# The fourth piece of q is scaled on GpSimd instead of VectorE

**Trace summary.** One profiled execution on the slowest core, in us unless ns is written; L12 is line 12 of the kernel. 1 busy time (PEld: TensorE's weight loads), 2 busy tenths in 40 slices (PEclk: granted clock), 3 DMA queues, 4 the chain that ended last, 5 costly groups with the idle time before them and its releaser, 6 DMA issues.

```text
span 602.5 us, 10048 instructions
## 1 busy us (share of the span) xinstructions
PE 511.0 (85%) x3888; PEld 496.4 (82%) x3888; DVE 380.9 (63%) x723; ACT 268.6 (45%) x526; POOL 100.4 (17%) x108
## 2 busy tenths in 40 slices
PE   0009945367999958999999999999999999999998
PEld 0009935356899937999999999999999999999997
DVE  4999999995888675888988775633135123502320
ACT  4935354494333444665776674551136014502320
POOL 2009364001000013117710020411100100010000
PEclk9999996689999967999999999999999999999999
DMA  8991000236966147777998645201000000000001
GB/s 317 350 199 39 1 1 0 82 146 180 244 135 148 52 128 256 244 240 195 278 340 258 236 155 182 79 5 49 28 1 0 14 27 0 1 27 14 1 1 39
DMA packets 63293, 70.73 MB, mean 117 GB/s; under 512 B 34976, under 2 KB 52768, under 8 KB 62736
## 3 DMA queue, kind: packets, MB, share of 16 engines
q1 hardware_dynamic: 57392, 59.87, 34.2%
q0 software_dynamic: 2880, 7.30, 4.1%
q10 hardware_dynamic: 2976, 2.96, 1.4%
HBM read 55.89 MB, written 14.22 MB: 116 GB/s over the span
## 4 chain that ended last, share of the span: by engine, by line
PE 71%; DVE 21%; DMA 4%; issue 3%; ACT 1%; SPq 0%; DVEq 0%; POOL 0%; POOLq 0%
PE twin L1701 30%; PE pair L1791 12%; PE twin L1745 11%; PE bank L1701 5%; DVE arena L925 2%; DVE arena L1021 2%; DVE arena L924 2%; DVE pair L1023 2%; DVE arena L1005 2%; PE bank L1568 1%; DVE arena L946 1%; PE twin L1587 1%; DMA arena<-in_a_im_dram 1%; DVE pair L970 1%; DVE arena L968 1%
## 5 line engine op out<-in xcount | busy, mean ns | idle before, releaser
L1446 DVE TENSOR_TENSOR HF<-arena,twin 128x384 f32<-128x384 f32 x48 | 26.6, 554 | 91.1 <-PE twin L1701 86.7
L884 ACT ACTIVATE arena<-twin 128x384 f32<-128x384 f32 x48 | 23.6, 492 | 134.6 <-PE twin L1701 134.5
L1701 PE MATMUL twin<-XNT,WG 128*128 128x384 f32 x432 | 82.9, 335 | 0.0
L1701 PE MATMUL twin<-XNT,WV 128*128 128x384 f32 x432 | 82.6, 334 | 0.0
L1701 PEld LDWEIGHTS twin<-XNT,WV 128*128 128x128 f32 x432 | 75.6, 188 | 0.0
L1791 PE MATMUL pair<-WO,HT 128*128 128x384 f32 x432 | 75.5, 334 | 0.0
L1701 PEld LDWEIGHTS twin<-XNT,WG 128*128 128x128 f32 x432 | 75.4, 188 | 0.1
L1791 PEld LDWEIGHTS pair<-WO,HT 128*128 128x128 f32 x432 | 74.9, 188 | 0.0
L1745 PE MATMUL twin<-W,HT 128*128 128x384 f32 (+1 forms) x384 | 69.2, 338 | 0.0
L1745 PEld LDWEIGHTS twin<-W,HT 128*128 128x128 f32 (+1 forms) x384 | 66.3, 181 | 0.2
L1493 PE MATMUL bank<-ident,arena 96*104 96x96 f32 x64 | 13.8, 371 | 44.4 <-DMA arena<-in_moe_w_gate_dram 43.5
(11 more groups left out here) (221 smaller groups left out, 952.6 us busy)
## 6 DMA issues: line engine op xcount, KB each, us to landing
S<-in_moe_w_dram SPq DMA_DIRECT2D x32, 768.0 KB, 7.0
kh_scratch<-arena SPq DMA_DIRECT2D x4, 1152.0 KB, 4.2
arena<-kh_scratch SPq DMA_DIRECT2D x6, 576.0 KB, 5.6
arena<-decay_scratch SPq DMA_DIRECT2D x14, 192.0 KB, 5.8
arena<-in_a_re_dram SPq DMA_DIRECT2D x4, 576.0 KB, 7.3
arena<-in_a_im_dram SPq DMA_DIRECT2D x4, 576.0 KB, 8.5
arena<-in_q_dram SPq DMA_DIRECT2D x4, 576.0 KB, 13.5
arena<-in_k_dram SPq DMA_DIRECT2D x4, 576.0 KB, 17.0
```

The source lines that it names most:

```text
L884: act.activation(SG[:, f % 2, :], bank[2 + f % 2][:, 0:TB], ACT.Silu)\
L1446: dve.tensor_tensor(HF[:, f % 2, :], SG[:, f % 2, :], bank[4 + f % 2][:, 0:TB], ALU.mult)\
L1701: last = pe.matmul(to, l, r, start=(n == 0), stop=(n == len(steps) - 1))
```

**Old kernel.**

- median of 3 runs: 604.69 us (604.02 to 607.16)
- profiled execution, its time / its span: 604.29 us / 602.5 us
- granted TensorE clock, mean: 0.963
- TensorE matmul busy: 511.0 us (85%)
- VectorE busy: 380.9 us (63%)
- ScalarE busy: 268.6 us (45%)
- GpSimd busy: 100.4 us (17%)
- chain that ended last: TensorE 71%, VectorE 21%, DMA 4%, issue 3%, ScalarE 1%

**Reference program.**

```python
def _attn_ref(q, k, v, a_re, a_im):            # q, k, v, a: (2, 8, 768, 48), float32
    mag = np.sqrt(a_re * a_re + a_im * a_im)
    scale = np.minimum(mag, 0.999) / (mag + 1e-06)
    a_re_n, a_im_n = (a_re * scale, a_im * scale)
    for t in range(S):
        ar, ai = (a_re_n[:, :, t, :, None], a_im_n[:, :, t, :, None])
        new_re = ar * S_re - ai * S_im
        new_im = ar * S_im + ai * S_re
        kv = np.einsum('bhd,bhe->bhde', k[:, :, t], v[:, :, t])
        S_re, S_im = (new_re + kv, new_im)
        y[:, :, t] = np.einsum('bhd,bhde->bhe', q[:, :, t], S_re)
    return y

def reference(...):
    x = attn_out.transpose(0, 2, 1, 3).reshape(1536, 384)
    x = _moe_ref(x, ...)       # 8 experts, 384 -> 1024 -> 384, relu
    return _moe2_ref(x, ...)   # rms norm, silu(x @ w_gate) * (x @ w_val), @ w_out
```

**Patch.** The loop on GpSimd that multiplies A by q goes over all four pieces instead of three. `scale_q` and its call on VectorE are removed, and with them the semaphore `q_scaled_last`; those who waited for it (`scale_k(3)` on VectorE, and TensorE ahead of its transposes of piece 3) wait for the fourth count of `q_scaled`. The order of all other instructions stays.

```diff
@@ gpsimd
-            for p in range(NPC - 1):
+            for p in range(NPC):
                 rows = slice(p * PS, (p + 1) * PS)
                 pool.wait_ge(qk_loaded[p], 32)
                 pool.wait_ge(s["prefix_done"], PIECE_DONE[p])
@@ vector
-            def scale_q(p):
-
-                dve.wait_ge(qk_loaded[p], 32)
-                dve.tensor_tensor(part(QH, p), part(A, p), both(part(qq, p)), ALU.mult)\
-                   .then_inc(s["q_scaled_last"], 1)
-
             def sharpen(p):
@@
-                if p < NPC - 1:
-                    dve.wait_ge(s["q_scaled"], p + 1)
-                else:
-                    dve.wait_ge(s["q_scaled_last"], 1)
+                dve.wait_ge(s["q_scaled"], p + 1)
@@
             sharpen(0)
             scale_k(0)
-            scale_q(3)
             inv_sum(2)
@@ tensor
-                if g == NG - NG // NPC:
-                    pe.wait_ge(s["q_scaled_last"], 1)
-                elif g % (NG // NPC) == 0:
+                if g % (NG // NPC) == 0:
                     pe.wait_ge(s["q_scaled"], g // (NG // NPC) + 1)
```

More of the change, by code:

```diff
@@ L284, in gated_scan_moe_glu_kernel @@
             inv_summed inv_ready
-            a_scaled prefix_prod prefix_done block_end x_put rest_prod rest_done q_scaled q_scaled_last k_half k_scaled inv_squares q_turned q_evac k_turned k_evac k_evac_late
+            a_scaled prefix_prod prefix_done block_end x_put rest_prod rest_done q_scaled k_half k_scaled inv_squares q_turned q_evac k_turned k_evac k_evac_late
             ends_ready ends_stored min_ready min_turned safe_ready
```

**Effect.** The edit cost 0.54% of the run time.

The changed kernel takes 607.68 us in the median of 5 runs (607.0 to 608.93), the kernel before, beside it, 604.02 us. The ratio is 1.0054 with a 95% interval of 1.0034 to 1.0073: slower by about half a per cent, 3.7 us. The profiled execution has a span of 606.4 us, 3.9 us more.

A forecast was written before the change was run, and what follows sets the result against it. VectorE was taken to bound the stage from the last prefix block to k's transposes, TensorE's products the end elsewhere. -2.47 us of work and +2.4 us of new waiting gave about 0: 604.6 us, range 603.0 to 606.2.

The forecast's parts named there:

- GpSimd runs beside VectorE without stretching it: After the last prefix block: VectorE's block multiply stays 0.95 us beside GpSimd, whose fourth product ends near 112.7 us.
- The 2.47 us taken from VectorE are not won: Before piece 2's sum of squares: VectorE idles for ScalarE's squares until about 115.6 us, +2.4 us waiting against -2.47 us.
- The slower rival: In the wide key multiply, VectorE and GpSimd hold each other up; whole 6.19 us on top, 610.9 us; chance 0.04.
- Nothing else changes: Behind the removed multiply: nothing is reordered, the stage ends where it did, TensorE gains nothing; about 0 at the end.

The follow-up runs named there:

- the third: Changed kernel, but GpSimd scales the last piece's first two blocks early, leaving one third of its fourth product beside VectorE's refinement: 604.80 us, ratio to before 1.0009.
- the later product: Changed kernel, but GpSimd starts its fourth product only when the keys of piece 0 are scaled: 605.34 us, ratio to before 1.0015.

**Why the prediction was wrong.**

The prediction said no change, 604.6 us within 603.0 to 606.2; measured were 607.68 us against 604.02. Its steps in turn:

**GpSimd runs beside VectorE without stretching it: wrong, and this is the main cause of the outcome.** The prediction concluded it from a block multiply of VectorE that takes 0.95 us with GpSimd busy and without. That instruction has one input in PSUM (its row says `arena<-arena,pair`, and `pair` is a PSUM buffer). The four instructions of VectorE that follow when the fourth product can start have both inputs in SBUF, and such an instruction did not get ahead while a GpSimd product ran: the second refining step took 6.07 us instead of 1.36, 4.71 us on the chain of VectorE. With two thirds of the product moved ahead and the last third left to VectorE, so that nothing overlaps, the step took 1.36 us and the kernel 603.07 us; with that third on GpSimd, 2.84 us and 604.80 us; with the product moved behind the first keys, another instruction with two SBUF inputs took 4.10 us instead of 1.36, and the kernel 605.34 us. With one input placed in PSUM the same step over 1024 columns took 1.22 us in the middle of the product, and the next one, 128 columns from SBUF, 3.75 us.

The trace of before held the sign. Its first three products of GpSimd, equally large, in its timeline (rows of GpSimd and VectorE alone), with the VectorE sums of squares (L979) beside the second and the third, and ahead of them two rows from the start of the running product:

```profile
45.57 3.23 POOL L484 TENSOR_TENSOR arena<-arena 128x288 f32<-128x288 f32 x2 [41.61 <-DVE arena L946]
46.49 1.66 DVE L970 TENSOR_TENSOR pair<-arena 128x864 f32<-128x864 f32 x1
...
75.20 5.08 POOL L497 TENSOR_TENSOR arena<-arena 128x2304 f32<-128x2304 f32 x1 [9.59 <-DVE arena L1027]
...
84.70 1.36 DVE L979 SCALAR_TENSOR_TENSOR arena<-arena 128x1152 f32<-128x1152 f32 x1
84.81 6.18 POOL L497 TENSOR_TENSOR arena<-arena 128x2304 f32<-128x2304 f32 x1 [4.53 <-DVE arena L1027]
...
95.60 1.36 DVE L979 SCALAR_TENSOR_TENSOR arena<-arena 128x1152 f32<-128x1152 f32 x1
95.71 6.19 POOL L497 TENSOR_TENSOR arena<-arena 128x2304 f32<-128x2304 f32 x1 [4.72 <-DVE arena L1027]
```

The second and third are 1.1 us longer because a sum of VectorE with two SBUF inputs began 0.11 us ahead of each and GpSimd waited for it; the first met no such sum. GpSimd was the one held there, so the row of VectorE looked undisturbed. Once VectorE was held too: its multiply at 46.49 us, with both inputs in SBUF, shows 1.66 us beside a product of GpSimd, where its six repeats with one input in PSUM (`twin`) show 1.05 or 1.06 us.

**The 2.47 us taken from VectorE are not won: right.** The sum of squares behind the removed multiply waited for ScalarE: 2.34 us of idle time were measured where 2.4 were forecast. ScalarE's squares in turn wait for the first scaled keys, which the stall delayed, so the idle time absorbed none of it: the sum started 4.77 us later.

**The slower rival, that the engines hold each other up: right in kind, given only a share of 0.04, and too large with 610.9 us.** It placed the conflict in the wide key multiply and put the whole 6.19 us on top. The held instruction was the second refining step, two ahead of that multiply. VectorE's first refining step began 0.11 us ahead of the product, so GpSimd lost about a microsecond of that to waiting itself, and the stall on VectorE was 4.71 us.

**Nothing else changes: wrong by one to two us the other way.** VectorE's last scaled keys came 4.77 us later and the token indices 5.05 us later, which should have shown as some 609 us. One more product also lengthens GpSimd's program, and with that the first gather of tokens is issued 1.15 us after its indices instead of 3.5. The first expert product came 3.96 us later, so 1.1 us were back by then, and the span was 3.9 us longer: the sum closes. The kernel before with two idle waits and one memset made in two on GpSimd, and nothing moved, took 601.68 us, 0.9969 of before; in its trace 1.6 us of the gain went with a higher granted clock of TensorE behind the gather (1.00, against 0.63 in the changed kernel), and are not shown to come from the gather. Against that kernel the change costs 1.0054 / 0.9969 = 1.0085, about 5.1 us, and within the two intervals 3.6 to 6.7 us; the stall of 4.7 us lies within. The kernel without overlap (0.9972 of before) takes the same time as this one within their intervals, so a third effect, if there is one, is too small for these runs.

**What to carry to other kernels.**

Before work goes to GpSimd, look at where the inputs of VectorE's instructions beside it lie: here those that read two tensors from SBUF waited for the whole GpSimd product, or held it up where they began first, and those with an input in PSUM did neither. Shown is this for float32 products of GpSimd that read SBUF. Proof that two engines run side by side must come from instructions of the same kind as those that will meet, and a VectorE instruction that is merely long can be one that waits. Where the work must overlap, cut it by the blocks in which its data are finished and let it run while VectorE reads from PSUM.

**What was not expected of the hardware.**

- The stall and GpSimd's own wait are counted as busy time. In three kernels (the change, the third, the later product) the held VectorE instruction of 1.36 us ended 1.22 us after the recorded end of GpSimd's.
- The time from GpSimd's wake-up to its first gather was 3.5 us in the kernel before and 1.15 to 1.2 us in every trace with a longer program. What in the program's length sets it was not tried and stays open.
- TensorE's granted clock for the last transposes of k differs between traces at the same place of the program. Stretches of the kernel before and of the changed kernel (columns: stretch, its length, busy us and count of PE, PEld, DVE, ACT and POOL, granted clock, DMA share, GB/s), a line each:

```profile
138.00:142.00 4.00, 2.82 (x24) 2.57 (x24) 2.79 (x4) 2.05 (x4) 1.60 (x7) 1.00 0.44 184
```

```profile
143.00:148.00 5.00, 4.49 (x24) 4.08 (x24) 2.12 (x4) 2.37 (x4) 1.60 (x7) 0.66 0.57 236
```

  The 24 transposes are done at 2.4 GHz in the first and partly at 1.2 GHz in the second, after 2.8 us of waiting in both; VectorE's copies behind them came 6.45 us later (140.77 and 147.22 us). At the token indices 1.4 us of that were gone again (5.05 us later): in the kernel before the next stage was still waiting then for a load, which landed at 150.2 us.
